# Expert stage of a linear-attention and MoE kernel: TensorE transposes the gathered tiles out of the gathered block, its program written out for 31 tiles, with eight gather lanes

### What does this kernel compute?

```python
def _attn_ref(r, k, v, w, u):                 # r, k, v: (4, 8, 768, 48)
    for t in range(S):
        kt, vt, rt = (k[:, :, t], v[:, :, t], r[:, :, t])
        cur = np.einsum('bhd,bhe->bhde', u[None] * kt, vt)
        y[:, :, t] = np.einsum('bhd,bhde->bhe', rt, state + cur)
        state = w[None, :, :, None] * state + np.einsum('bhd,bhe->bhde', kt, vt)
    return y

def _moe_ref(x, w_gate, w1, w2):              # x: (3072, 384), 8 experts, F = 1024
    logits = x @ w_gate
    expert_idx = np.argmax(logits, axis=1)
    probs = softmax(logits)
    gate_w = probs[np.arange(N), expert_idx]
    for e in range(E):
        mask = expert_idx == e
        xe = x[mask]
        h = np.maximum(xe @ w1[e], 0.0)
        out[mask] = gate_w[mask, None] * (h @ w2[e])
    return out

def _moe2_ref(x, w_in, w_out):                # d_ff = 2048
    h = x @ w_in
    g = np.where(h > 0.0, h, np.exp(np.minimum(h, 0.0)) - 1.0)
    return g @ w_out

def reference(...):
    x = _attn_ref(...)  # to (3072, 384), one row for each token
    return _moe2_ref(_moe_ref(x, ...), ...)
```

### Which lines change?

The buffers `xcur`, the DVE function `v_cur` and the semaphore `xcur_done` are gone. TensorE's `x_pose` waits for the gather itself and takes its input from `xg`. As the address in `xg` and the lane are now constants in the program, TensorE's loop over tiles is written out for all 31 tiles in Python, in the same order as before. DVE's loop has two tiles in its body. The gathers use eight semaphores in turn. SyncE waits for transposes where it waited for copies.

```diff
-XG = 4
+XG = 8
-        xcur = two(ex, "xcur", [P, D])
...
-            sp.wait_ge(s.xcur_done, 3)
+            sp.wait_ge(s.x_posed, 2)
...
-            sp.wait_ge(s.xcur_done, KF2)
+            sp.wait_ge(s.x_posed, KF2 + 2)
...
-            def v_cur(i, lane, use, fresh):
-
-                if not fresh:
-                    dve.wait_ge(s.x_posed, i - 1)
-                    dve.sem_inc(s.dve_turn, 1)
-                dve.wait_ge(s.xg_in[lane], 16 * use + 16)
-                dve.tensor_copy(xcur[lane % 2][:, :], xg[:, bass.ds(i, 1), :].rearrange("p o d -> p (o d)")).then_inc(s.xcur_done, 1)
...
-            with dve.Fori(0, NI // XG - 1) as j:
-                for u in range(XG):
-                    i, slot = XG * j + XG - 1 + u, (u + 1) % 2
-                    v_cur(i + 1, u, j + 1, False)
+            with dve.Fori(1, NI // 2 - 1) as j:
+                for u in range(2):
+                    i, slot = 2 * j + 1 + u, (u + 1) % 2
                     v_relu(i, slot, False)
                     v_x(i + 1, 1 - slot, False)
-                    v_out(i - 1, 1 - slot, XG // 2 * j + 1 + u // 2, False)
+                    v_out(i - 1, 1 - slot, j, False)
                     v_hT(i, slot, False)
...
-            def x_pose(i, slot, fresh):
-                pe.wait_ge(s.xcur_done, i + 1)
+            def x_pose(i, slot, use, fresh):
+                pe.wait_ge(s.xg_in[i % XG], 16 * use + 16)
                 if not fresh:
                     pe.wait_ge(s.xlo_done, i)
                 for k in range(KD):
-                    last = pe.transpose(bank[0][:, P * k:P * k + P], xcur[slot][:, P * k:P * k + P], ident[:, :])
+                    last = pe.transpose(bank[0][:, P * k:P * k + P], xg[:, i, P * k:P * k + P], ident[:, :])
                 last.then_inc(s.x_posed, 1)
...
-                turn = pe.value_load(tile_turn[0:1, bass.ds(i, 1)], min_val=0, max_val=E - 1)
-                sl = pe.value_load(tile_slot[0:1, bass.ds(i, 1)], min_val=0, max_val=1)
+                turn = pe.value_load(tile_turn[0:1, i:i + 1], min_val=0, max_val=E - 1)
+                sl = pe.value_load(tile_slot[0:1, i:i + 1], min_val=0, max_val=1)
...
-            with pe.Fori(1, (SLOT_TILES - 1) // 2) as j:
-                for u in range(2):
-                    i = 2 * j + u
-                    up(i, u, False)
-                    x_pose(i + 1, 1 - u, False)
-                    down(i - 1, 1 - u, False)
-                    h_pose(i, u, False)
...
+            for i in range(SLOT_TILES):
+                up(i, i % 2, i == 0)
+                x_pose(i + 1, (i + 1) % 2, (i + 1) // XG, False)
+                if i:
+                    down(i - 1, (i - 1) % 2, i == 1)
+                h_pose(i, i % 2, i == 0)
+            down(SLOT_TILES - 1, 0, False)
```

More of the change, by code:

```diff
@@ L279, in build @@
             idx_y_done = sem("idx_y_done")
-            xcur_done = sem("xcur_done")
             x_posed = sem("x_posed")
@@ L804, in v_out @@
                 dve.tensor_copy(ye[slot][:, :], bank[5][:, 0:D]).then_inc(s.ye_done, 1)
-            v_cur(0, 0, 0, True)
             v_x(0, 0, True)
-            v_cur(1, 1, 0, True)
             rlink(dve.tensor_tensor(upto[:, :, :], iota_e[:, :].unsqueeze(2).to_broadcast([P, E, SLOT_TILES]),
@@ L823, in _ @@
             v_hT(0, 0, True)
-            v_cur(2, 2, 0, False)
             v_relu(1, 1, True)
@@ L828, in _ @@
             v_hT(1, 1, True)
-            v_cur(3, 3, 0, False)
             v_relu(2, 0, False)
@@ L1205, in down @@
                 last.then_inc(s.down_done, 1)
-            x_pose(0, 0, True)
+            x_pose(0, 0, 0, True)
             pe.wait_ge(s.placed, 1)
[L1209 to L1215, removed]
-            with pe.Fori(1, (SLOT_TILES - 1) // 2) as j:
-                for u in range(2):
-                    i = 2 * j + u
-                    up(i, u, False)
-                    x_pose(i + 1, 1 - u, False)
-                    down(i - 1, 1 - u, False)
-                    h_pose(i, u, False)
[L1223 to L1228, removed]
+            for i in range(SLOT_TILES):
[5 more added lines that the diff above has]
+            down(SLOT_TILES - 1, 0, False)
             pe.wait_ge(s.ye_done, SLOT_TILES)
```

### What does the profiler show before the change?

The page is one execution under the profiler, slowest core; times in us unless marked ns, Lnnn a source line. Parts: engine busy times, 40 slices in busy tenths (PEclk is TensorE's granted clock), DMA queues, the critical chain, the costliest instruction groups (busy, mean ns, idle before and its releaser), DMA issues.

```text
span 920.9 us, 16123 instructions
## 1 busy us (share of the span) xinstructions
PE 856.3 (93%) x5027; PEld 739.4 (80%) x5028; DVE 419.0 (46%) x767; ACT 249.2 (27%) x504; POOL 416.7 (45%) x314
## 2 busy tenths in 40 slices
PE   4999997499989898989995899999999999999997
PEld 4998987388988797978895688888888888888885
DVE  7888797634444434444332455333223323233221
ACT  2333332021212121212120333323323323323322
POOL 8656662458954637343401243343342343342332
PEclk9999999599999999999997799999999999999999
DMA  5888982274542222216001000100100100100000
GB/s 159 249 252 247 269 242 92 76 269 121 204 152 95 85 85 85 94 63 245 17 26 45 7 26 10 44 18 9 43 27 1 43 26 0 43 26 0 35 1 35
DMA packets 46261, 82.10 MB, mean 89 GB/s; under 512 B 6416, under 2 KB 21648, under 8 KB 45840
## 3 DMA queue, kind: packets, MB, share of 16 engines
q1 hardware_dynamic: 37632, 64.51, 21.9%
q0 software_dynamic: 3584, 11.01, 4.3%
q10 hardware_dynamic: 5008, 6.11, 1.8%
HBM read 66.08 MB, written 15.53 MB: 89 GB/s over the span
## 4 chain that ended last, share of the span: by engine, by line
PE 70%; issue 14%; DVE 6%; POOL 3%; SPq 3%; DMA 2%; ACT 1%; POOLq 0%; DVEq 0%; ACTq 0%; PEldq 0%
PE bank L1166 9%; PE bank L1168 9%; PE bank L1167 9%; PE bank L1255 5%; PE bank L1257 5%; PE bank L1256 5%; PE bank L1269 5%; PE bank L1271 5%; PE bank L1270 5%; PE bank L1191 3%; POOL glo L568 2%; DVE xcur L782 2%; PE bank L1067 2%; PE bank L1107 2%; PE bank L1161 1%
## 5 line engine op out<-in xcount | busy, mean ns | idle before, releaser
L568 POOL TENSOR_TENSOR glo<-gf,ghi 128x512 fp32r<-128x512 f32 x96 | 124.2, 1294 | 242.1 <-ACT ghi L1011 242.1
L1026 ACT ACTIVATE he<-bank 128x512 f32<-128x512 f32 x96 | 57.4, 598 | 265.3 <-PE bank L1257 265.3
L1255 PE MATMUL bank<-x2hi,win_hi 128*128 128x512 f32 x288 | 115.2, 400 | 1.8 <-DVE x2lo L856 1.8
L867 DVE TENSOR_SCALAR he<-he 128x512 f32<-128x512 f32 x96 | 40.8, 425 | 162.4 <-ACT he L1026 162.4
L1269 PE MATMUL bank<-ghi,wout_hi 128*128 128x512 f32 x288 | 112.3, 390 | 1.2 <-POOL glo L568 1.2
L1257 PE MATMUL bank<-x2hi,win_lo 128*128 128x512 f32 x288 | 113.3, 393 | 0.0
L1256 PE MATMUL bank<-x2lo,win_hi 128*128 128x512 f32 x288 | 113.2, 393 | 0.0
L1271 PE MATMUL bank<-ghi,wout_lo 128*128 128x512 f32 x288 | 112.2, 390 | 0.0
L1270 PE MATMUL bank<-glo,wout_hi 128*128 128x512 f32 x288 | 112.1, 389 | 0.0
L1166 PE MATMUL bank<-w_sb,hThi 128*128 x248 | 86.5, 349 | 9.9 <-issue 8.1
L1167 PE MATMUL bank<-w_sb,hThi 128*128 x248 | 83.9, 338 | 0.0
(11 more groups left out here) (175 smaller groups left out, 1559.6 us busy)
## 6 DMA issues: line engine op xcount, KB each, us to landing
w_raw_up<-w SPq DMA_DIRECT2D x12, 768.0 KB, 5.6
w_raw_down<-w SPq DMA_DIRECT2D x12, 768.0 KB, 6.6
w_raw<-w SPq DMA_DIRECT2D x24, 256.0 KB, 4.4
y_rows<-ye ACTq DMA_DIRECT2D x31, 192.0 KB, 1.9
k_in<-kT SPq DMA_DIRECT2D x48, 96.0 KB, 2.9
r_in<-rT SPq DMA_DIRECT2D x48, 96.0 KB, 3.2
kn_in<-kn SPq DMA_DIRECT2D x24, 192.0 KB, 3.4
vT_in<-vT SPq DMA_DIRECT2D x48, 96.0 KB, 3.2
```

What stands on the lines that cost most here:

```text
L568: pool.tensor_tensor(glo[f % GS][:, :], gf[f % 2][:, :], ghi[f % GS][:, :].bitcast(F32), ALU.subtract).then_inc(s.g_lo, 1)
L1026: act.activation(he[f % 2][:, :], bank[3 + f % 2][:, :], ACT.Exp).then_inc(s.exp_done, 1)
L1255: pe.matmul(bank[3 + f % 2][:, :], win_hi[:, k, cols], x2hi[par][:, k, :], start=(k == 0), stop=False)
```

### What were the times without the change?

| what | value |
|---|---|
| median of 3 runs | 925.34 us (923.95 to 928.6) |
| profiled execution's own time | 922.64 us |
| its span | 920.9 us |
| TensorE busy in the span | 856.3 us (93%) |
| DVE busy | 419.0 us (46%) |
| GpSimd (POOL) busy | 416.7 us (45%) |
| ACT busy | 249.2 us (27%) |
| share of DVE line 782 (`xcur` copy) in the chain that ended last | 2% |
| share of TensorE | 70% |
| granted TensorE clock, mean | 0.975 |

### What was predicted before the run?

The prediction took TensorE to bound the expert stage, with 17.3 us lost to pauses there. Taking 17 from 925.3 us gave 908.3 us; it predicted 908.5 us, with a range of 904 to 916.

### Faster or slower?

Run time went down by 2.1%.

The kernel after took 903.84 us, median of 10 executions (901.97 to 907.41), against 923.34 us for the kernel before, median of 10 (919.1 to 928.6). The ratio is 0.979, with a 95% interval from 0.9764 to 0.9815: 19.5 us less by the medians, between 17.1 and 21.8 by the interval.

What follows compares the result with a forecast made beforehand.

Steps and rivals of the forecast that it cites:

- Main cause: Expert stage: DVE's SBUF-to-SBUF copy into xcur, 3.78 us, is held until GpSimd's weight split is done; TensorE waits at x_pose.
- The other DVE work is not held: Expert stage: DVE's operations other than the copy read PSUM and should not be held; no size given.
- Both pauses: TensorE's wait at x_pose and the late register loads before down, 8.1 us in 7 places, both go with the copy.
- The lanes pay nothing that shows: Gathers: more lanes only let GpSimd's first weight split start a little earlier, where TensorE doesn't wait for it.
- The way to the other side: TensorE's written-out program runs short of instructions: 1.16 us in each of 31 tiles, 36 us added, some 944 us; slower, 0.05.
- The step that missed: the sum: Whole kernel: nearly all of the 17 us lost to pauses comes back, 925.3 - 17 = 908.3 us.
- The term for the copies: Tile 2 to tile 30: 283.63 us against 266.3 at 9.51 us each, so 17.3 us lost to pauses.

### Why was the prediction right in its mechanism and missed in its sum?

- **Main cause, as predicted.** The gain comes from TensorE no longer waiting for a DVE copy that GpSimd's weight split held. In the kernel before, each of the 14 copies of 128x384 from SBUF to SBUF that began inside one of GpSimd's split operations took 0.88 to 3.78 us and ended 0.21 to 0.23 us after that operation; the other 18 took 0.35 to 0.41 us. Where a copy took 3.78 us, TensorE waited for it and then paused again, some 12.30 us for a tile instead of 9.51. From tile 2 to tile 30 the kernel before took 283.62 us and the kernel after 266.46: 17.16 us. With the copies moved from DVE to ACT and TensorE's program left as it was, each took 0.51 to 0.53 us even inside a split, the distance was 266.47 us and the kernel took 902.81 us, beside 924.54 us for the kernel before in the 13 executions measured with it.
- The Trainium skill states this as a lock: SBUF — State Buffer, section "Who interferes with whom", says that DVE and GpSimd share a pair of ports, which the one that comes first holds for its whole instruction, and that a copy on DVE can enter a mode that needs it. The traces agree: the copy of 3.78 us ended 0.21 us after GpSimd's operation, and where the copies were put back with nobody waiting for them one of 5.78 us also ended 0.21 us after it. The same section of the Trainium skill says that ACT never waits for another engine. The copies on ACT bear that out, at 514 to 529 ns all 32. That DVE ran its copies in such a mode no row here names.
- **The other DVE work is not held, as predicted.** Beside a split operation of 6.82 us two subtractions that each read PSUM and SBUF took 1.29 us together in the kernel after, and all 62 of them 678 to 692 ns each, beside a split or not.
- **Both pauses went, as predicted.** The forecast took the "issue" pauses of some 1.16 us ahead of the down matmuls for a consequence of the wait at the transposes. In the kernel before, the register loads for those matmuls began at 352.43 us, just as a wait of 1.15 us ended, and the first down matmul came 1.18 us after the transposes; in a tile without a wait the loads were done 0.6 us before the transposes began. With the copies on ACT, TensorE's loop and register loads are as before and these pauses are gone; with the program written out and DVE's copies kept, seven are left, of 6.9 us in all.
- **The lanes pay nothing that shows, as predicted.** With four gather lanes in place of eight the kernel after took 903.59 us, against 903.84 us with eight.
- **The way to the other side didn't happen.** The forecast feared a pause of 1.16 us in each tile if the written-out program ran short of instructions. From tile 2 to tile 30 every tile of the kernel after takes 9.51 to 9.53 us, the length of an undisturbed tile in the loop.
- **The step that missed: the sum.** It took 17 us from 925.3 us and came to 908.3 us, with 904 us as the lower end of the range; the kernel took 903.84 us. The term for the copies was right in size, 17 us against 17.16 measured. The value that the sum started from was too high: 925.3 us was the median of three executions, and over ten the same kernel took 923.34 us. And one term was put at nothing. The copy of tile 0 stood behind DVE's last routing operations, so transposing from the gathered block also starts the stage 0.8 us sooner. With both, 923.34 - 17.16 - 0.80 = 905.4 us. The other 1.5 us are not placed. These 18.0 us lie inside the measured interval of 17.1 to 21.8 us, and the stretch before the first gather, which the change doesn't touch, differs by up to 4.7 us between traces. The lower end of the range left no room for a starting value that was 2 us too high.
- **What stays open.** With TensorE's program written out and DVE's copies kept, the kernel was 4.8 us (2.2 to 7.1) faster than the kernel before by the medians. Part of that goes with the granted clock: among executions with a mean of 0.977 or more the two were some 3 us apart. In the one trace of it, 27 of the 28 tiles are 1.72 us shorter in all, and one is 1.37 us longer with the clock at half for some 3 us. Where the rest lies isn't settled. The gain doesn't hang on it: with TensorE's loop kept and the copies on ACT the time was as low as after the change. No run left GpSimd's split out or moved it. That the split holds the copies rests on where they begin and end and on their length on ACT.

### What carries over to other kernels?

When an operation of DVE is ten times longer in some places than in others, look at what GpSimd does at its end: copies that end just after a long GpSimd operation each time, as all 14 slow ones did here, are likely held by it. Here the copy on ACT and the direct read of the source both took the hold away. What such a hold costs is read from who waits for the result: the same held copies cost TensorE 17 us where it needed them and 0.6 us where it didn't. A wait at the front of TensorE's queue can be dearer than its own length, when register loads stand behind it and come late too: with 1.15 us of waiting a tile became 2.79 us longer.

### What did the runs show of the hardware that had not been expected?

- A wait and a pause of TensorE, 0.57 us busy in 2.40, were followed in one place of one trace by some 3 us at half the granted clock, which made that tile 13.66 us instead of 12.29. Three other tiles with such waits in that trace took 12.21 to 12.23 us.
- At the last tile's down TensorE waited 1.7 to 1.8 us in every trace. In four of the six the granted clock was then at half, the lower of its two levels, for 3.4 us and the stretch from tile 30's relu transposes to the end took 432.4 to 432.7 us; in the other two it stayed full and the stretch took 430.4 and 429.9 us. Those 3.4 us in the kernel after and in the one with the copies on ACT (start:end, length, each engine's busy time, granted clock, DMA share, GB/s):

```profile
472.40:475.80 3.40, 3.40 (x13) 3.40 (x12) 0.00 (x0) 0.00 (x0) 0.00 (x0) 0.51 0.00 0
```

```profile
474.10:477.50 3.40, 3.21 (x19) 2.89 (x17) 0.08 (x1) 0.00 (x0) 0.00 (x0) 1.00 0.02 5
```

  TensorE has 13 matmuls in the one and 19 in the other. Whether the 2 us vary from one execution to the next or belong to an edit, one trace of each kernel doesn't show.
- The stretch before the first gather, with the same code in all, ended between 169.33 and 174.04 us in six profiled executions, a spread of 4.7 us that is a quarter of the effect studied here. A difference of one or two microseconds between spans says nothing until it is placed in a stretch that the change touches.
